# Where in the load queue the third step's raw weights are issued, in a fused attention and two-layer feed-forward kernel

### What is the reference?

```python
# q, k, v: (4, 8, 576, 64); w_in: (512, 2048), w_out: (2048, 512), two pairs
scores = scale * q @ k.T
scores = where(scores >= max(scores) - tau, scores, -1e9)
x = softmax(scores) @ v            # reshaped to (2304, 512)
h = x @ w_in1;  x = (h - tanh(h)) @ w_out1
h = x @ w_in2;  x = (h * sigmoid(h)) @ w_out2
```

### Which lines change?

Passes count from `z = 0`. In every pass but the first, the load of the raw weights of step `j + 2` at `j = 0` (the pass's third step) is no longer issued inside the pass, but before the projection of the pass in front, ahead of the weight loads of that projection's steps 5 to 27 (counted from 0), and so ahead of the store or the `load_next` that follow them. Its waits stay the same.

```diff
                 for j in range(FP):
                     u = FP * z + j + 2
-                    if u < JOBS:
+                    if u < JOBS and (z == 0 or j > 0):
                         load_w(u)
                     if j in NEXT_STORE_AT and nexts:
                         store_next(nexts[NEXT_STORE_AT[j]])
                     if j in W2_AHEAD:
                         for i in W2_AHEAD[j]:
                             load_w2(BATCHES * z + i)
+                if z + 1 < PASSES:
+                    load_w(FP * z + FP + 2)
                 for i in range(W2_SLOTS, BATCHES):
                     load_w2(BATCHES * z + i)
```

### What did one profiled run look like?

The page is one execution under the profiler, slowest core; times in us unless marked ns, Lnnn a source line. Parts: engine busy times, 40 slices in busy tenths (PEclk is TensorE's granted clock), DMA queues, the critical chain, the costliest instruction groups (busy, mean ns, idle before and its releaser), DMA issues.

```text
span 1014.5 us, 18094 instructions
## 1 busy us (share of the span) xinstructions
PE 991.1 (98%) x6002; PEld 900.0 (89%) x6002; DVE 830.2 (82%) x1633; ACT 715.9 (71%) x1441; POOL 462.4 (46%) x509
## 2 busy tenths in 40 slices
PE   6999999999999999999999999999999999999998
PEld 5666667776769999999999999999999999999998
DVE  8999999999988899598996989776894559935675
ACT  6999999999977765577646757387654676457642
POOL 5999999999967420264004540074201450024000
PEclk9999999999999999999999999999999999999999
DMA  6244454634212858437783567538675247734286
GB/s 217 77 174 158 175 188 142 225 110 164 97 49 101 291 192 254 157 115 259 224 252 107 197 220 247 174 118 292 197 253 172 64 169 238 237 125 166 78 253 210
DMA packets 57867, 181.00 MB, mean 178 GB/s; under 512 B 5040, under 2 KB 6576, under 8 KB 57776
## 3 DMA queue, kind: packets, MB, share of 16 engines
q1 hardware_dynamic: 57488, 179.78, 53.0%
q10 hardware_dynamic: 288, 0.07, 0.0%
HBM read 145.75 MB, written 34.08 MB: 177 GB/s over the span
## 4 chain that ended last, share of the span: by engine, by line
PE 86%; DVE 5%; DMA 3%; issue 2%; ACT 1%; POOL 1%; SPq 0%; ACTq 0%; DVEq 0%; POOLq 0%
PE b L1393 31%; PE b L1311 28%; PE scores L1272 10%; PE pv L1235 10%; PE tps L1294 7%; DMA w_raw<-w_in 3%; DVE g_op L1132 1%; DVE w_op L1043 1%; DVE x_sum L1066 1%; DVE c L1118 1%; POOL w_sum L566 1%; DVE c L1101 0%; DVE b L1086 0%; ACT b L838 0%; DVE stage L1051 0%
## 5 line engine op out<-in xcount | busy, mean ns | idle before, releaser
L1311 PE MATMUL b<-x_op,w_op 128*128 128x384 f32 x2016 | 355.4, 335 | 5.1 <-ACT b L838 5.0
L1311 PEld LDWEIGHTS b<-x_op,w_op 128*128 128x128 f32 x2016 | 349.0, 188 | 9.7 <-ACT b L838 8.6
L1393 PE MATMUL b<-g_op,w 128*128 128x384 f32 x2016 | 352.6, 334 | 0.5 <-DVE g_op L1132 0.5
L1393 PEld LDWEIGHTS b<-g_op,w 128*128 128x128 f32 x2016 | 349.4, 188 | 2.0 <-issue 2.0
L566 POOL TENSOR_TENSOR w_sum<-w_raw 128x256 f32<-128x256 f32 x94 | 75.2, 800 | 260.5 <-DMA w_raw<-w_in 132.1
L975 DVE TENSOR_SCALAR_CACHE_REDUCE probs<-scores,fine 128x576 f32<-128x576 f32 x144 | 116.9, 812 | 12.1 <-PE scores L1272 11.5
L880 ACT ACTIVATE g_op<-c 128x768 fp32r<-128x768 f32 x96 | 81.2, 846 | 61.0 <-DVE c L1118 34.2
L1272 PEld LDWEIGHTS scores<-k_lo,q_parts 128*128 128x128 f32 x336 | 63.8, 193 | 65.1 <-issue 38.3
L1043 DVE TENSOR_TENSOR w_op<-w_sum,w_op 128x512 fp32r<-128x512 f32 x94 | 77.1, 820 | 53.8 <-ACT w_op L793 49.3
L642 POOL TENSOR_SCALAR probs<-probs,rinv 128x576 f32<-128x576 f32 x144 | 109.3, 759 | 19.5 <-DVE rinv L1000 12.7
L1007 DVE SCALAR_TENSOR_TENSOR probs<-scores,stats,probs 128x576 f32<-128x576 f32 x144 | 117.8, 818 | 0.1
(11 more groups left out here) (89 smaller groups left out, 1338.1 us busy)
## 6 DMA issues: line engine op xcount, KB each, us to landing
w<-scr SPq DMA_DIRECT2D x168, 512.0 KB, 4.5
w_raw<-w_in SPq DMA_DIRECT2D x56, 512.0 KB, 3.8
scr<-w_op SPq DMA_DIRECT2D x8, 1792.0 KB, 8.5
scr<-stage SPq DMA_DIRECT2D x8, 1792.0 KB, 8.4
k_raw<-k_in SPq DMA_DIRECT2D x15, 576.0 KB, 5.8
q_raw<-q_in SPq DMA_DIRECT2D x15, 576.0 KB, 8.0
v_all<-v_in SPq DMA_DIRECT2D x16, 320.0 KB, 3.2
stage_raw<-w_in SPq DMA_DIRECT2D x8, 512.0 KB, 4.2
```

Of the source, the lines that this page charges most:

```text
L1311: last = pe.matmul(out, a, b, start=fresh and k == 0 and i == 0, stop=k == 1 and i == 2, skip_group_check=True)
L1393: last = pe.matmul(bank[n][kind], x, y, start=fresh and q == 0 and f == 0 and i == 0, stop=q == 3 and f == 1 and i == 2, skip_group_check= ...
```

### How long did it take before?

| | |
|---|---|
| time, median of 3 | 1015.45 us (1014.68 to 1015.56) |
| the profiled execution: time, span | 1016.35 us, 1014.5 us |
| granted TensorE clock | full (1.00) |
| TensorE busy | 991.1 us (98% of the span), 6002 matmuls |
| VectorE, ScalarE, GpSimd busy | 830.2, 715.9, 462.4 us |
| traffic | 181.00 MB, mean 178 GB/s |
| TensorE busy from 417.00 to 437.20 us (start of pass 2) | 19.05 of 20.20 us |
| from 537.00 to 557.00 us (start of pass 3) | 19.95 of 20.00 us |
| from 655.00 to 675.00 us (start of pass 4) | 19.98 of 20.00 us |
| from 773.00 to 793.00 us (start of pass 5) | 18.70 of 20.00 us |
| from 891.00 to 911.00 us (start of pass 6) | 18.75 of 20.00 us |

### What was predicted before the run?

TensorE, busy 98% of the span, was taken to bound the kernel. Savings of 1.04 + 1.30 + 1.25 = 3.6 us from 1015.45 gave 1011.8 us, range 1010.9 to 1013.4.

### What happened to the run time?

The edit hardly moved the run time (-0.43%).

The kernel with the change takes 1011.15 us (median of 6, 1011.0 to 1011.47), against 1015.48 us before (median of 6, 1014.68 to 1017.88): a ratio of 0.9957, 95% interval 0.9946 to 0.9969, so 4.3 us or 0.43% faster. That is in the range of the prediction (1010.9 to 1013.4), near its lower end. In the later comparisons the kernel before, timed 18 and 15 times more, had medians of 1015.87 and 1016.01 us; against these the gain is 4.7 to 4.9 us. Its times spread over 3 us, those after the change over 0.5 us.

What follows compares the result with a forecast made beforehand.

Steps and rivals of the forecast that it cites:

- The cause: Start of a pass: third step's raw weights, issued late, hold ScalarE 2.17 us in pass 5; TensorE idles 1.30 us.
- The link through the seed copy: Start of passes 5 and 6: ScalarE's wait delays its next task, the seed copy, so TensorE idles 1.30 and 1.25 us.
- The added transfer: Head of five projections: one more 512 KB load, 3.8 us, making 8.3 us in all, expected to add no idle time.
- the 8.4 us lead: Projection: each block is issued four steps of 2.1 us, or 8.4 us, ahead and lands in 4.5 us.
- The feared loss: First four passes' projections: store plus raw load make first blocks 1.5 us late each, 6 us lost, 1017.9 us; slower 0.04.
- The sum: Starts of passes 2, 5 and 6: TensorE idle times of 1.04, 1.30 and 1.25 us removed, 3.6 us saved.
- the price of the stalls: Starts of passes 2, 5 and 6: each stall counted as TensorE's idle time, 1.04, 1.30 and 1.25 us.
- 1.30 and 1.25 us: Starts of passes 5 and 6: TensorE idle time behind the late seed copy, counted as saved.
- 1.04 us: Pass 2, one step later than in passes 5 and 6: TensorE idle time behind the seed copy, counted as saved.
- practically full: Starts of the third and fourth passes: the table shows them full, so no saving was counted there.

### Why was the prediction right, and where a term was too small?

**The cause was named rightly.** The prediction said that the load of the third step's raw weights came late behind the store (or behind the next layer's blocks), that ScalarE stood on it, that its seed copy was late and TensorE idle. With the load moved for passes 5 and 6 alone the kernel took 1012.8 us against 1015.87, and with it moved for passes 2 to 4 alone 1014.08 against 1016.01 (the kernel before, timed beside each): 3.1 and 1.9 us, together 5.0, about the 4.3 to 4.9 us of the whole change. The main cause of the gain is that the load no longer stands behind the 1536 KB store at the start of passes 5 and 6: with the load kept inside the pass and only put ahead of that store, these two passes were as short as with the change (116.8 us from projection to projection instead of 118.4). Behind the store it took 7.2 us to land and came 8.8 us into pass 5, and the engines can use it from 6.6 us into the pass on; ahead of the store it landed in 3.7 us, 3.9 us into the pass.

The Trainium skill, DMA: Bandwidth & Descriptors, section Queues, rings and completion order, says that each DMA engine takes up a row's descriptors in ring order. The trace agrees: at the start of pass 5 before the change, the load issued 0.5 us behind the store landed 1.4 us after it.

**The link through the seed copy was right, in passes 5 and 6.** With the seed copy put ahead of ScalarE's wait and the load as late as before, each of these passes gained 1.2 us of its 1.5. The whole kernel gained 1.5 us and not 2.4, so at the median that edit made passes 2 to 4 about 1 us longer.

**The added transfer costs nothing, as forecast.** The prediction reckoned that one more 512 KB load at the head of a projection stays within the 8.4 us lead of its blocks. After the change the last 23 steps of a projection take 48.1 us as before, the blocks land in 4.5 us as before, and with the load issued behind the projection's last weight load, not at its head, the time is the same, 1011.15 us. The feared loss of 1.5 us in each of four projections, to 1017.9 us, did not come.

**The sum was too small: 3.6 us forecast, 4.3 measured** (4.7 to 4.9 against the later timings of the kernel before). The step that fell short is the price of the stalls, in two terms.

- Passes 5 and 6 were put at 1.30 and 1.25 us, the idle time of the matmul rows. They gained 1.57 and 1.51. The idle time of the weight loads at the same spot (1.62 and 1.57 us) is the better measure of such a stall. It holds for the whole kernel: over the hidden phases the weight loads idled 9.7 us before and 4.2 after, 5.5 us less, and the matmuls 5.1 and 1.0, 4.1 us less, where the two spans differ by 5.3 us. With the load moved for passes 5 and 6 alone the weight loads idled 6.1 us and with it moved for passes 2 to 4 alone 7.4, so 1.9 and 3.2 us more than after the change, and these spans are 1.9 and 3.2 us longer. The Trainium skill, Perfetto Trace Analysis, section Tensor Engine Instruction (MATMUL, LD_WEIGHTS), says that the end reported for a matmul is computed from its size and isn't observed. By that rule the idle time after it is uncertain as well. The trace agrees, in that matmul gaps of 1.30 and 1.25 us went with losses of 1.57 and 1.51 us.
- Passes 2 to 4 were put at 1.04 us, since the one trace of before showed a stall in pass 2 and none in passes 3 and 4. In that trace pass 2 lost 1.43 us, by the distance between projections. And "practically full" was one execution. In another, with the old order in these passes, pass 4 lost 1.2 us and pass 2 only 0.6. By the run that moved the load for passes 2 to 4 alone, the three are worth 1.9 us at the median.

**What the prediction did not see** is a second path in passes 2 to 4. GpSimd takes the next layer's block ahead of the third step's sums in its program, and VectorE has the splits of both in one order. With the load put ahead of these blocks but still issued at the start of the pass, the load landed in 3.5 us and the first block was there only 5.7 us into pass 2 (3.9 after the change); VectorE's split of it ran 0.75 us later, TensorE still idled 1.03 us, and the pass lost 1.0 us. There the load had to leave the start of the pass; in passes 5 and 6 it only had to get ahead of the store.

**The scatter fell too.** The kernel before ran between 1014.68 and 1017.88 us, the kernel after between 1011.0 and 1011.47, and moving the load for passes 2 to 4 alone was enough for that (1013.97 to 1014.29), while moving it for passes 5 and 6 alone was not (1011.62 to 1015.25). What makes the landing times at the start of a pass differ from one execution to the next stays open.

### What carries over to other kernels?

A load that is needed some microseconds into a stage should not be queued behind a large transfer that nobody waits for, such as the store of a result; if its buffer is free earlier, issue it before the stage ends, where a lead of 10 us did as well as one of 60. When a stall hangs on a landing time, look at every stage that has the same order of transfers, also at those that show no stall in the one trace, and take the spread of the measured times as a sign that they do stall in others. Price a stall of TensorE by the idle time of its weight loads, less what they idle there without the stall (after the change 0.34 to 0.38 us at the start of passes 2 to 4, none in passes 5 and 6), and not by the gap between matmuls alone.

### What was not expected of the hardware?

The same two blocks and raw load, issued in the same order at the start of pass 4, cost the pass nothing in one execution and 1.2 us in another, at the full granted clock in both: the raw load landed in 4.9 us in the one and in 6.7 us in the other. And a late block was only in part hidden by the engines between it and TensorE. In pass 2, with the load issued ahead of the next layer's blocks, GpSimd got the first of them 1.85 us later into the pass than after the change (5.71 against 3.86), VectorE's split of it started 0.75 us later (11.25 against 10.50), and the pass became 1.0 us longer.
